# Diagonal sums of a decayed attention: from matmuls with u to products and a reduction, passed through DRAM

### What does this kernel compute?

```python
def _attn_ref(r, k, v, w, u):                 # r, k, v, w: (4, 8, 768, 48), u: (8, 48)
    state = np.zeros((B, H, D, D))
    for t in range(S):
        cur = np.einsum('bhd,bhe->bhde', u[None] * kt, vt)
        y[:, :, t] = np.einsum('bhd,bhde->bhe', rt, state + cur)
        state = wt[:, :, :, None] * state + np.einsum('bhd,bhe->bhde', kt, vt)
...
x = attn_out.transpose(0, 2, 1, 3).reshape(B, S, H * D)     # (4, 768, 384)
x = _moe_ref(x, ...)    # 4 causal softmax-attention experts, the 2 best of them per token
return _moe2_ref(x, ...)  # x + relu(layernorm(x) @ w_ch1) @ w_ch2
```

### What does the change do?

The products r*k and r*k*u are made by GpSimd on the tiles as they were loaded (positions on partitions: partition p holds positions 6p to 6p+5), u being broadcast to all partitions; VectorE sums over the 48 channels. Since these sums stand six positions to a partition and are needed as position-in-chunk by chunk, they are stored to a DRAM scratch and loaded back in the other order. The matmuls against `ublk` and the copy of their result are gone, and the semaphore waits follow.

```diff
+    a_scr = nc.dram_tensor("a_scratch", [2, 2, S], F32, kind="Internal").ap()
...
-        ublk = sb("ublk", [P, HP, 2], on=p1)
-        rk = sb("rk", [P, 2, S], on=p1)
+        ubc = sb("ubc", [P, HP, PW], on=p1)
+        ruk = sb("ruk", [P, 2, RUN], on=p1)
...
+        asum = sb("asum", [P, 2, NR], on=p1)
+        adiag = sb("adiag", [P, 2, 2, NC], on=p1)
...
 # SyncE
-            sp.wait_ge(u_zero, 1)
-            for hh in range(2):
-                sp.dma_start(ublk[hh * HALF:hh * HALF + D, :, hh:hh + 1],
-                             u.rearrange("(g h) d -> h d g", h=2)[hh].unsqueeze(2),
-                             allow_slow_non_contiguous=True).then_inc(small_in, 16)
+            sp.dma_start(ubc[:, :, :].rearrange("p q n -> p (q n)"),
+                         u.rearrange("h d -> (h d)").partition_broadcast(P)).then_inc(small_in, 16)
...
+            def store_sums(un, i):
+                sp.wait_ge(asum_ok, un + 1)
+                sp.dma_start(a_scr[i % 2].rearrange("h (p c) -> p h c", p=P), asum[:, :, :]).then_inc(asum_stored, 16)
+
+            def load_sums(un, i):
+                sp.wait_ge(asum_stored, un * 16 + 16)
+                if i >= 2:
+                    sp.wait_ge(vdiag_ok, un - 1)
+                sp.dma_start(adiag[:, i % 2, :, :], a_scr[i % 2].rearrange("h (c p) -> p h c", p=P),
+                             allow_slow_non_contiguous=True).then_inc(adiag_in[i % 2], 16)
+
             sp.wait_ge(pad_ok, PREP)
+            sp.wait_ge(rk_ok, 1)
             load_rkw(0, 2)
+            store_sums(0, 0)
...
 # SyncE, turn
+                load_sums(un, i)
...
                 if exists(un + 3):
+                    sp.wait_ge(rk_ok, un + 2)
                     sp.wait_ge(pad_ok, un * PREP + 2 * PREP)
                     load_rkw(b, i + 3)
...
                     store_y(un - 1, b, i - 1)
+                if exists(un + 1):
+                    store_sums(un + 1, i + 1)
...
 # GpSimd
+            def diagonal_sums(un, b, i):
+
+                hp = i % HP
+                pool.wait_ge(rkw_in[i % 2], (b * (HP // 2) + i // 2 + 1) * (PREP * 16))
+                pool.wait_ge(asum_ok, un)
+                pool.tensor_tensor(ruk[:, :, :], nat_r[:, i % 2, :, :], nat_k[:, i % 2, :, :],
+                                   ALU.mult).then_inc(rk_ok, 1)
+                pool.wait_ge(rk_ok, un + 1)
+                terms = ruk[:, :, :].rearrange("p h (c d) -> p h c d", d=D)
+                pool.tensor_tensor(terms, terms, ubc[:, hp, :].rearrange("p (h d) -> p h d", h=2).unsqueeze(2)
+                                   .to_broadcast([P, 2, NR, D]), ALU.mult).then_inc(ruk_ok, 1)
+
             def diagonal(un, b, i):
 
                 par = i % 2
-                pool.wait_ge(adiag_ok, un + 1)
+                pool.wait_ge(adiag_in[par], (b * (HP // 2) + i // 2 + 1) * 16)
...
+            pool.wait_ge(small_in, 32)
+            diagonal_sums(0, 0, 0)
 
             def turn(un, b, i):
                 if i >= 1:
                     diagonal(un - 1, b, i - 1)
                 if exists(un + 1):
+                    diagonal_sums(un + 1, b, i + 1)
                     keys(un + 1, i + 1)
...
             def first_x():
 
                 pool.wait_ge(pad_ok, NU * PREP)
-                pool.wait_ge(asum_full, NU)
+                pool.wait_ge(rk_ok, NU)
...
 # VectorE
-            def products(un, i):
-
-                dve.wait_ge(k_out, un + 1)
-                if i >= 2:
-                    dve.wait_ge(asum_full, un - 1)
-                dve.tensor_tensor(rk[:, i % 2, :].rearrange("x (p c) -> x p c", c=NR),
-                                  r_bank(un).rearrange("x (c p) -> x p c", c=NR),
-                                  kT[:, :].rearrange("x (p c) -> x p c", c=NR), ALU.mult).then_inc(rk_ok, 1)
-
-            def sums_out(un, i):
-
-                if i >= 2:
-                    dve.wait_ge(vdiag_ok, un - 1)
-                dve.tensor_copy(adiag[:, i % 2, :, :].rearrange("p c h -> p (c h)"),
-                                kv_ps[:, KVW:KVW + 2 * NC]).then_inc(adiag_ok, 1)
+            def sums(un):
+                dve.wait_ge(ruk_ok, un + 1)
+                dve.wait_ge(asum_stored, un * 16)
+                dve.tensor_reduce(asum[:, :, :].rearrange("p h c -> p (h c)"),
+                                  ruk[:, :, :].rearrange("p h (c d) -> p (h c) d", d=D), AX.X, ALU.add
+                                  ).then_inc(asum_ok, 1)
...
                     queries(un + 1, i + 1)
-                    products(un + 1, i + 1)
                 if i >= 1:
                     y_half(un - 1, i - 1, 1)
+                if exists(un + 1):
+                    sums(un + 1)
...
 # TensorE
                 pe.wait_ge(khat_ok, un + 1)
-                pe.wait_ge(rk_ok, un + 1)
+                pe.wait_ge(qhat_ok, un + 1)
...
-            def sums(un, i):
-
-                pe.wait_ge(rk_ok, un + 1)
-                if i == 0:
-                    pe.wait_ge(small_in, 48)
-                if i >= 1:
-                    pe.wait_ge(adiag_ok, un)
-                for c in range(NC):
-                    last = pe.matmul(kv_ps[:, KVW + 2 * c:KVW + 2 * c + 2], rk[:, i % 2, c * C:(c + 1) * C],
-                                     ublk[:, i % HP, :], start=True, stop=True, skip_group_check=True)
-                last.then_inc(asum_full, 1)
...
-                sums(un, i)
```

More of the change, by code:

```diff
@@ L107, in build @@
         state = sb("state", [P, NC, 2, HALF], on=p1)
-        adiag = sb("adiag", [P, 2, NC, 2], on=p1)
+        asum = sb("asum", [P, 2, NR], on=p1)
+        adiag = sb("adiag", [P, 2, 2, NC], on=p1)
         vdiag = sb("vdiag", [P, NC, PW], on=p1)
@@ L208, in build @@
         rk_ok = sem("rk_ok")
-        asum_full = sem("asum_full")
-        adiag_ok = sem("adiag_ok")
-        u_zero = sem("u_zero")
+        ruk_ok = sem("ruk_ok")
+        asum_ok = sem("asum_ok")
+        asum_stored = sem("asum_stored")
+        adiag_in = [sem("adiag_in0"), sem("adiag_in1")]
         a_full = sem("a_full")
@@ L533, in diagonal @@
                                    vc[:, par, :, :, 0:D],
-                                   adiag[:, par, :, :].unsqueeze(3)
+                                   adiag[:, par, :, :].rearrange("p h c -> p c h").unsqueeze(3)
                                    .to_broadcast([P, NC, 2, D]),
@@ L686, in keys_out @@
                     act.wait_ge(khat_ok, un)
-                    act.wait_ge(rk_ok, un)
                 act.wait_ge(k_full, un + 1)
@@ L706, in _ @@
             padded(0, 2, 1)
-            act.wait_ge(small_in, 48)
+            act.wait_ge(small_in, 32)
             def turn(un, b, i):
@@ L907, in states @@
                 dve.wait_ge(kv_full, un + 1)
-                sums_out(un, i)
                 for hh in range(2):
@@ L952, in in_range @@
                 dve.tensor_reduce(row_ok[:, :], inside[:, :], AX.X, ALU.min).then_inc(flags_ok, 1)
-            dve.memset(ublk[:, :, :], 0.0).then_inc(u_zero, 1)
             dve.wait_ge(const_ok, 4)
@@ L960, in _ @@
             queries(0, 0)
-            products(0, 0)
+            sums(0)
             def turn(un, b, i):
```

### What did one profiled run look like?

One profiled execution on the slowest core, in us unless ns is written; L12 is line 12 of the kernel. 1 busy time (PEld: TensorE's weight loads), 2 busy tenths in 40 slices (PEclk: granted clock), 3 DMA queues, 4 the chain that ended last, 5 costly groups with the idle time before them and its releaser, 6 DMA issues.

```text
span 866.3 us, 16577 instructions
## 1 busy us (share of the span) xinstructions
PE 835.0 (96%) x6154; PEld 779.8 (90%) x6154; DVE 450.8 (52%) x1045; ACT 308.8 (36%) x682; POOL 75.9 (9%) x89
## 2 busy tenths in 40 slices
PE   4899999998999999999999999999999999999998
PEld 4888888888888899999889999988899998889998
DVE  4889999997445542223556223255542223565221
ACT  4345454452344532123444112244422224453111
POOL 2223332332000000000001000000000000000000
PEclk9699999999899999999999999999999999999999
DMA  9154647553300000001000000200000000000000
GB/s 263 43 138 113 182 124 204 132 114 88 97 1 1 2 2 19 19 23 53 2 1 1 19 11 10 75 1 1 2 10 10 20 19 1 1 1 2 19 19 19
DMA packets 73277, 40.22 MB, mean 46 GB/s; under 512 B 57216, under 2 KB 72576, under 8 KB 73216
## 3 DMA queue, kind: packets, MB, share of 16 engines
q1 hardware_dynamic: 72944, 38.16, 15.8%
q0 software_dynamic: 272, 1.18, 0.4%
HBM read 29.89 MB, written 9.44 MB: 45 GB/s over the span
## 4 chain that ended last, share of the span: by engine, by line
PE 79%; DVE 16%; issue 3%; DMA 0%; DVEq 0%; ACT 0%; SPq 0%; ACTq 0%
PE sc_ps L1318 27%; PE tp L1436 17%; PE mx_ps L1358 9%; PE tp L1346 4%; DVE grow L865 4%; PE sc_ps L1453 4%; DVE suf L849 3%; PE tp L1318 3%; PE mx_ps L1318 3%; PE mx_ps L1453 2%; DVE state L921 2%; PE sc_ps L1335 2%; DVE at L898 1%; DVE state L912 1%; PE kv_ps L1258 1%
## 5 line engine op out<-in xcount | busy, mean ns | idle before, releaser
L824 ACT ACTIVATE hT_hi<-sc_ps 128x256 fp32r<-128x256 f32 x144 | 55.3, 384 | 203.1 <-PE sc_ps L1318 203.1
L1318 PE MATMUL sc_ps<-aT_hi,w_hi 128*128 128x256 f32 x432 | 123.5, 286 | 0.0
L1318 PE MATMUL sc_ps<-aT_hi,w_lo 128*128 128x256 f32 x432 | 122.3, 283 | 0.0
L1318 PE MATMUL sc_ps<-aT_lo,w_hi 128*128 128x256 f32 x432 | 122.2, 283 | 0.0
L991 DVE TENSOR_REDUCE nmax<-sc_ps 128x1 f32<-128x768 f32 (+2 forms) x96 | 59.8, 623 | 88.3 <-PE sc_ps L1335 87.1
L1162 DVE SCALAR_TENSOR_TENSOR hT_lo<-sc_ps,hT_hi 128x256 fp32r<-128x256 f32 x144 | 60.7, 424 | 72.8 <-ACT hT_hi L824 72.1
L1436 PE MATMUL tp<-w_hi,hT_hi 128*128 128x384 f32 x288 | 97.3, 338 | 0.0
L1436 PE MATMUL tp<-w_hi,hT_lo 128*128 128x384 f32 x288 | 96.8, 336 | 0.0
L1436 PE MATMUL tp<-w_lo,hT_hi 128*128 128x384 f32 x288 | 96.7, 336 | 0.0
L1358 PE MATMUL mx_ps<-v_sb,pT 128*128 128x64 f32 x672 | 82.5, 274 | 0.0
L1318 PEld LDWEIGHTS sc_ps<-aT_hi,w_hi 128*128 128x128 f32 x432 | 82.3, 190 | 0.0
(11 more groups left out here) (167 smaller groups left out, 1645.5 us busy)
## 6 DMA issues: line engine op xcount, KB each, us to landing
nat_w<-in_w SPq DMA_DIRECT2D x16, 288.0 KB, 3.3
nat_k<-in_k SPq DMA_DIRECT2D x16, 288.0 KB, 3.7
nat_r<-in_r SPq DMA_DIRECT2D x16, 288.0 KB, 4.4
vc<-in_v SPq DMA_DIRECT2D x32, 144.0 KB, 2.8
stage<-in_moe_w_ch SPq DMA_DIRECT2D x6, 768.0 KB, 6.3
x_scratch<-ystage SPq DMA_DIRECT2D x16, 288.0 KB, 2.8
out<-ost SPq DMA_DIRECT2D x24, 192.0 KB, 1.9
xs<-x_scratch SPq DMA_DIRECT2D x3, 1152.0 KB, 6.1
```

Source lines behind the costliest of these rows:

```text
L824: nc.scalar.activation(hT_hi[:, n % FT, :], sc_ps[:, n % 4 // 2, n % 2, 0:TF], ACT.Relu).then_inc(h_hi, 1)
L1318: last = pe.matmul(o, a, c, start=(i == 0), stop=(i == len(ops) - 1), skip_group_check=True)
```

### How long did it take before?

| | before |
|---|---|
| median of 3 runs | 874.01 us (867.82 to 877.65) |
| profiled execution, its time / its span | 867.82 / 866.3 us |
| PE busy | 835.0 us (96%) |
| DVE busy | 450.8 us (52%) |
| ACT busy | 308.8 us (36%) |
| POOL busy | 75.9 us (9%) |
| DMA packets | 73277, of them 57216 under 512 B |

### Faster or slower?

The edit cost 1.3% of the run time.

The changed kernel takes 884.87 us (median of 4, 882.79 to 885.76) where the kernel before took 872.17 us beside it: ratio 1.0133, 95% interval 1.01 to 1.0167. It is slower by over 1%, and stands above the range. The profiled execution took 885.20 us, with a span of 883.7 us. The profiled execution of before (867.82 us) was the fastest of its four, so the two traces lie 17.4 us apart where the medians lie 12.7 apart; what is read from these two traces is one execution against one.

What follows compares the result with a forecast made beforehand. VectorE was taken to bound settled first-stage turns (11.72 of 12.00 us), TensorE the early ones. Savings in settled turns, start, early turns and last turn summed to about 11 us, 10 kept: 864 us, range 856 to 873.

Steps and rivals of the forecast that it cites:

- The step that failed: First-stage turns: GpSimd, busy a third of a turn, takes two more products like its 1.15 us vdiag without slowing VectorE; cost nothing.
- VectorE's own work: Each turn: loses rk product (0.87 us) and adiag copy (0.08), gains a reduction put at 0.7; net 0.25 us saved.
- The way through DRAM: Sums made a turn ahead; store and scattered load, at 2.8 us a transfer, have some 12 us.
- The forecast's strongest way to the slower side: Scattered loads over 10 us, so vdiag, next product and khat late: 1 us a turn, 884 us; slower by over 1%: 0.12.
- Start and early turns: Turn 0 gains 2 us, first transposes not waiting for rk 1 us; of turns 1 to 6, 2.5 us come back.
- the loop of fourteen turns: After turn 0: 3 us in settled turns, 1 us in turns without weight split, 2.5 us in turns 1 to 6.
- The last turn: End of the first stage: 1.45 us of matmuls stand on the path to the last outputs and come off.
- the forecast's sum: Whole kernel: all first-stage savings together about 11 us, of which 10 were kept.

### Why was the prediction wrong?

**Main cause.** The change puts two GpSimd products of 1.40 us, with inputs in SBUF, beside VectorE's four state updates, which read two tensors from SBUF each. They hold the updates up, and VectorE is the engine that sets the pace (busy for 11.7 of 12.0 us in the settled part, in both kernels). The updates went from 0.417 to 0.679 us each, 14.7 us over fourteen turns. With the two products moved behind GpSimd's khat, to where VectorE reads PSUM, and nothing else altered, the kernel took 861.88 us instead of 884.87 (ratios to the kernel before, each measured beside it, 0.9837 and 1.0133). With the products alone added to the kernel before, the four updates of a turn took 3.88 us instead of 1.75 and the kernel 934.71 us.

**The step that failed** is the term at which GpSimd's products were put: nothing. The forecast gave as its reason that GpSimd "is busy a third of a turn, and the 2.34 us of grow scans take as long with its khat beside them": from one group of VectorE instructions that wasn't hindered it was taken that none would be. In place of nothing the products cost 14.7 us of held updates over fourteen turns. Those scans read one tensor from PSUM and one from SBUF. They are unhindered in every trace here (460 ns before and after). The instructions that were hindered, the state updates and the weight split, are the ones with both tensor inputs in SBUF. The sign stood in the trace of before: of 64 state updates the median took 352 ns and the longest 687, where vdiag ran beside them (the three figures are shortest, median and longest in ns):

```profile
L921 DVE SCALAR_TENSOR_TENSOR state<-state,whole x64: 350/352/687, 31.3 to 216.0; 128x128 f32<-128x128 f32 x64
```

After the change the longest took 1451 ns.

The Trainium skill states this rule in "SBUF — State Buffer", section "Who interferes with whom": "A DVE instruction with two SBUF inputs contends with a GpSimd instruction that reads SBUF". Its section "SBUF: two separate sides" adds that the one that starts first blocks the other for the whole instruction. This case's traces agree to about 0.2 us: an update of 0.35 us took up to 1.45 us beside a product of 1.40 us, a product took 1.85 us when VectorE's weight split was there first, and that weight split, 0.74 us long by itself, ended 0.54 us after the vdiag that had started before it.

**VectorE's own work, a product and a copy out and a reduction in: right.** A saving of 0.25 us a turn was forecast; the product was 0.87 us start to start, the copy 0.08, the reduction is 0.66, so it is 0.29.

**A second hold, not forecast.** GpSimd's multiplication of v by the sums (vdiag) no longer waits for a matmul result and now starts ahead of VectorE's weight split, which went from 0.743 to 1.279 us, nine times: 4.8 us. With products of a sixth of the size it stayed at 1.26, and with the products alone added to the kernel before, where vdiag still waits, it took 0.75: so it belongs to vdiag. Together with the 14.7 us that makes 19.5; less the 0.29 us saved in each of fourteen turns, 4.1, it leaves 15.4. VectorE's idle time between the same two points fell from 9.6 to 8.2 us, which makes it 14.0, and the traces show 14.5 (189.03 against 174.55 us).

**The way through DRAM: right as far as the runs can tell.** The forecast gave the store of the sums and the load back 12 us of slack at 2.8 us a transfer; they landed in 3.2 and 3.0 us, and no vdiag waited for one. Without them the changed kernel took 883.71 us, ratio 1.0105 (1.0074 to 1.0136) where it had 1.0133 (1.01 to 1.0167). The forecast's strongest way to the slower side, the scattered load coming late, named 884 us and the wrong mechanism: the agreement of the time is chance.

**Start and early turns: smaller than forecast in the traces.** Turn 0 and the first transposes were to give 3 us and gave 1.85. Matmuls there do cost: with six small ones a turn put back, the first state updates came at 30.87 us instead of 28.63 in the changed kernel, and at 32.24 instead of 28.01 in the one with the products moved. For the loop of fourteen turns 6.5 us in all were forecast; with the products moved it gave 3.9 (170.6 against 174.55 us).

**The last turn: not as forecast, and the cause is open.** 1.45 us of matmuls were to come off. From the last turn's state updates to the second stage it took 21.5 us instead of 16.9, with TensorE's granted clock at 0.53 where it had been 0.88 (205 to 222 us). It was 21.5 us with the products moved too, and 21.5 and 22.1 us with matmuls put back, so neither is the cause. It was also 21.3 us in the kernel before with only the products added, whose last turn is untouched by them. So the 4.6 us may lie in the one execution of the kernel before that was profiled, its fastest, and needn't be the change's.

**How near the rest of the forecast was.** With the two calls swapped the median fell from 875.16 to 861.88 us, by 13.3 us (ratio 0.9837, 0.9768 to 0.9906), where about 10 were forecast. So the forecast's sum is near what the kernel gains without that hold. Its terms can't be checked to a microsecond, and 864 us beside 861.88 is in part luck: the traces set the slowest execution of the one kernel (865.55 us) against the fastest of the other (867.82 us) and show only 2.2 of the 13.3 us. What the swap does show is where the error of the forecast lies: in the order of two calls on the engine that had time to spare.

### What carries over to other kernels?

An engine with idle time is not free: before GpSimd is given work that reads SBUF, look at which VectorE instructions will run beside it, and how many tensors each reads from SBUF. Place it beside instructions that read PSUM, or beside reductions: VectorE's products of 768 elements from one tensor in PSUM and one in SBUF kept their 0.93 to 0.95 us, and the reduction, with its one input in SBUF, its 0.75 us with vdiag beside it. An instruction whose longest time is twice its median in the present trace is the warning. When a variant is slower, compare the mean time of each unchanged instruction first: here two groups of unchanged shape, held for 14.7 and 4.8 us, gave more than the whole loss of the loop, 14.5 us.

### What did the runs show of the hardware?

- The hold comes in whole instructions, not as a share of speed: two updates of 0.35 us took 2.86 us beside two products of 1.40 us, and the other two of that turn were not hindered. It hit either engine: in the kernel with the products moved, vdiag took 1.61 to 1.63 us instead of 1.17 in eight of the nine turns with a weight split, where VectorE's part of it had begun first.
- A hold can cost more than its own length. In the kernel before with the products added, 2.1 us a turn of held updates, 30 us in all, went with 60 us of time (934.71 against 875.16). There TensorE, granted half its clock for long stretches (0.50 in 80 to 92 and 116 to 128 us), was what VectorE waited for, 42.2 us in all. In the changed kernel, with 1.40 us less for TensorE a turn and updates held for 1.05 us a turn, such waits were 5.2 us. That the hold brought the clock down is not shown.
- Dips of the granted clock came in every variant of the first stage but one, at other places in each, and the one without them in its loop (167.5 us for fourteen turns) was not faster in its median: 867.09 us (ratio 0.9934), where the same kernel without the matmuls put back took 861.88 (0.9837), with dips.
